# Expert weights' high parts made by ScalarE, one branch for unused slots on GpSimd, and fewer pads ahead of slot 3's rows

**Profiler page.** One profiled execution on the slowest core, in us unless ns is written; L12 is line 12 of the kernel. 1 busy time (PEld: TensorE's weight loads), 2 busy tenths in 40 slices (PEclk: granted clock), 3 DMA queues, 4 the chain that ended last, 5 costly groups with the idle time before them and its releaser, 6 DMA issues.

```text
span 1042.0 us, 20851 instructions
## 1 busy us (share of the span) xinstructions
PE 993.6 (95%) x6546; PEld 864.9 (83%) x6547; DVE 520.8 (50%) x1142; ACT 347.9 (33%) x651; POOL 457.3 (44%) x379
## 2 busy tenths in 40 slices
PE   4999999999999999999999999999899999999992
PEld 3888888888889899899898998997778888877781
DVE  5788888888846435435344353363413222231211
ACT  3777777777721111211211111112122222221210
POOL 4877887776302002113012021044547667575620
PEclk9999999999999999999999999998999999999997
DMA  7676556672453320200200200066697887878400
GB/s 250 225 242 230 180 179 236 234 261 63 111 181 90 111 61 1 75 17 21 71 0 30 60 0 30 1 242 233 203 361 240 279 268 247 297 247 264 144 32 20
DMA packets 62989, 157.28 MB, mean 151 GB/s; under 512 B 11102, under 2 KB 23518, under 8 KB 58720
## 3 DMA queue, kind: packets, MB, share of 16 engines
q1 hardware_dynamic: 43216, 80.35, 24.6%
q0 software_dynamic: 16992, 71.33, 18.9%
q10 hardware_dynamic: 2736, 5.00, 1.7%
HBM read 139.78 MB, written 18.19 MB: 152 GB/s over the span
## 4 chain that ended last, share of the span: by engine, by line
PE 72%; DMA 9%; issue 6%; POOL 2%; POOLq 2%; DVE 2%; ACT 1%; SPq 1%; DVEq 0%; ACTq 0%
PE psum L796 20%; PE psum L804 18%; PE psum L708 8%; PE psum L740 8%; DMA w_sb<-w_experts 7%; PE psum L722 7%; PE psum L947 4%; PE psum L927 4%; PE psum L865 1%; POOLq L656 1%; POOL w_sb L612 1%; DMA routed<-pad_rows 1%; PE psum L857 1%; POOL out L651 1%; PE psum L937 0%
## 5 line engine op out<-in xcount | busy, mean ns | idle before, releaser
L612 POOL TENSOR_TENSOR w_sb<-w_raw,w_sb 128x1024 f32 (+1 forms) x64 | 151.4, 2390 | 98.8 <-DMA w_sb<-w_experts 73.1
L1250 DVE TENSOR_TENSOR g<-psum,tanh 128x384 f32<-128x384 f32 x96 | 53.4, 557 | 204.9 <-ACT tanh L1049 204.9
L1049 ACT ACTIVATE tanh<-psum 128x384 f32<-128x384 f32 x96 | 47.2, 492 | 280.2 <-PE psum L796 280.2
L796 PE MATMUL psum<-x_hi,win_hi 128*128 128x384 f32 x384 | 132.4, 345 | 0.0
L796 PE MATMUL psum<-x_hi,win_lo 128*128 128x384 f32 x384 | 129.2, 336 | 0.0
L796 PE MATMUL psum<-x_lo,win_hi 128*128 128x384 f32 x384 | 128.9, 336 | 0.0
L927 PE MATMUL psum<-w_sb,xt_hi 128*128 (+1 forms) x368 | 120.3, 408 | 6.4 <-DVE xt_lo L1357 2.5
L991 ACT ACTIVATE prob<-psum,negmax 128x576 f32<-128x576 f32 x144 | 101.2, 740 | 57.1 <-DVE negmax L1162 57.1
L947 PE MATMUL psum<-w_sb,ht_hi 128*128 (+1 forms) x368 | 115.7, 395 | 4.5 <-DVE ht_lo L1363 3.3
L1179 DVE SCALAR_TENSOR_TENSOR prob<-psum,thr,prob 128x576 f32<-128x576 f32 x144 | 112.0, 815 | 13.2 <-ACT prob L991 4.8
L708 PE MATMUL psum<-klo,qst 128*128 128x288 f32 x320 | 102.1, 338 | 16.8 <-DVE qst L1214 12.4
(11 more groups left out here) (160 smaller groups left out, 1744.3 us busy)
## 6 DMA issues: line engine op xcount, KB each, us to landing
w_raw<-w_experts SPq DMA_DIRECT2D x64, 512.0 KB, 4.2
w_sb<-w_experts POOLq DMA_DIRECT2D x32, 1024.0 KB, 8.3
raw<-qk SPq DMA_DIRECT2D x16, 640.0 KB, 4.4
khi<-qk POOLq DMA_DIRECT2D x16, 640.0 KB, 6.9
qst<-qk POOLq DMA_DIRECT2D x16, 576.0 KB, 8.4
xr<-routed ACTq DMA_DIRECT2D x19, 257.0 KB, 5.0
raw<-q_packed SPq DMA_DIRECT2D x16, 288.0 KB, 6.2
x_t<-xpair SPq DMA_DIRECT2D x16, 288.0 KB, 2.2
```

Of the source, the lines that this page charges most:

```text
L612: pool.tensor_tensor(w_sb[:, columns(o + EW, CH)], raw_part[:, n * CH:n * CH + CH], w_sb[:, columns(o, CH)], ALU.subtract).then_inc(wlo_re ...
L796: last = pe.matmul(hps[f % 2], w[:, o:o + P], x[:, c, :], start=c == 0 and n == 0, stop=c == DC - 1 and n == 2)
```

**Timings so far.**

| | value |
|---|---|
| time, median of 3 runs | 1043.72 us (1040.44 to 1046.17) |
| profiled execution: time, span | 1043.61 us, 1042.0 us |
| TensorE matmul busy | 993.6 us (95%) |
| ScalarE busy, GpSimd busy, VectorE busy | 347.9, 457.3, 520.8 us |
| GpSimd subtraction of 128x1024 (L612) | 64, mean 2390 ns, 151.4 us |
| GpSimd idle ahead of them for high parts, expert stage | 73.1 us, 12 times |
| expert_hidden to expert_hidden, steady | 12.4 us |
| last matmul ends | 1024.1 us |
| granted clock 940 to 960 us; 760 to 940 us | 0.92; 1.00 |
| w_raw transfers, w_sb transfers | 64 of 512 KB, 32 of 1024 KB |

**Computes.**

```python
logits = x @ w_gate                       # x: 2304 x 512
e_idx = np.argmax(logits, axis=1)
gate_w = softmax(logits)[np.arange(N), e_idx]
eom = 1.0 / (1.0 + np.exp(-(x @ w_output_gate)))
for e in range(8):
    mask = e_idx == e
    h = np.maximum(x[mask] @ w1[e], 0.0)  # w1[e]: 512 x 1024
    ye = h @ w2[e]                        # w2[e]: 1024 x 512
    out[mask] = gate_w[mask, None] * eom[mask, e, None] * ye
```

**Modification.** ScalarE waits for the raw pieces, copies each into the high part of `w_sb` with `w_high`, and GpSimd's `split_lo` waits for these copies; the casting transfers of experts 2 to 7 are gone. GpSimd has one branch around the work of a slot, with the scatter first. SyncE loads slot 3's rows after three pads, and stores the five others after it without waiting for them; it also waits for the last output stores in GpSimd's place. VectorE makes `y_tok` ahead of `y_out`.

```diff
--- before.py
+++ after.py
@@ -228,10 +228,11 @@
         total_done, table_step, table_ready, pads_stored = sem("total_done"), sem("table_step"), sem("table_ready"), sems("pads_stored", 2)
 
         wraw_loaded, whi_loaded = [sems(f"w{n}raw_loaded", PIECES) for n in (1, 2)], [sems(f"w{n}hi_loaded", 2) for n in (1, 2)]
-        wlo_ready = sems("wlo_ready", 2)
+        wlo_ready, whi_made, high_step = sems("wlo_ready", 2), sems("whi_made", 2), sem("high_step")
+        all_stored = sem("all_stored")
         xr_loaded, xt_done, xthi_ready, xtlo_ready, meta_ready = sems("xr_loaded", 2), sem("xt_done"), sem("xthi_ready"), sem("xtlo_ready"), sem("meta_ready")
         h3_done, relu_ready, ht_done, hthi_ready, htlo_ready, y3_done = sem("h3_done"), sem("relu_ready"), sem("ht_done"), sem("hthi_ready"), sem("htlo_ready"), sem("y3_done")
-        y_scaled, yout_ready, y_stored = sem("y_scaled"), sem("yout_ready"), sems("y_stored", 2)
+        ytok_ready, yout_ready, y_stored = sem("ytok_ready"), sem("yout_ready"), sems("y_stored", 2)
         scatter_step = sem("scatter_step")
 
         block = whole.enter_context(nc.Block())
@@ -288,7 +289,7 @@
         LAST_OF_PAIR = (NK, GROUPS - 1)
         SUMS_AT = (2, 0)
 
-        FIRST_PADS = 2
+        FIRST_PADS = 3
         X_PARTS, QK_PARTS = 6, 32
 
         def load_x(engine, k):
@@ -418,7 +419,7 @@
                 sp.dma_start(routed[bass.ds(r, P), :], pad_rows[:, :]).then_inc(pads_stored[min(e // FIRST_PADS, 1)], 16)
 
             sp.wait_ge(pads_known, 1)
-            for e in range(FIRST_PADS + 1):
+            for e in range(FIRST_PADS):
                 pad(e)
             sp.wait_ge(pads_stored[0], 16 * FIRST_PADS)
             sp.wait_ge(scattered, 16 * BT * BLOCKS)
@@ -426,16 +427,19 @@
             sp.wait_ge(meta_ready, 1)
             sp.wait_ge(xt_done, 1)
             load_rows(sp, 2, 0)
-            for e in range(FIRST_PADS + 1, E):
-                pad(e)
-            sp.wait_ge(pads_stored[1], 16 * (E - FIRST_PADS))
             sp.wait_ge(meta_ready, 2)
             sp.wait_ge(xt_done, 2)
             load_rows(sp, 3, 1)
+            for e in range(FIRST_PADS, E):
+                pad(e)
             load_raw(1, 1, w2_raw, None)
             with sp.Fori(2, E) as e:
                 load_raw(e, 0, w1_raw, 0)
                 load_raw(e, 1, w2_raw, 1)
+            stored = [sp.value_load(table[0:1, T_OUT + s:T_OUT + s + 1], min_val=16, max_val=16 * SLOTS) for s in range(2)]
+            for s in range(2):
+                sp.wait_ge(y_stored[s], stored[s])
+                sp.sem_inc(all_stored, 1)
 
 
         @block.gpsimd
@@ -605,9 +609,12 @@
 
                 raw_part = w1_raw if part == 0 or isinstance(e, int) and e == 0 else w2_raw
                 for n in pieces:
-                    if n % (PIECES // 2) == 0:
-                        pool.wait_ge(whi_loaded[part][n // (PIECES // 2)], 16 * e + 16)
-                    pool.wait_ge(wraw_loaded[part][n], 16 * e + 16)
+                    if isinstance(e, int):
+                        if n % (PIECES // 2) == 0:
+                            pool.wait_ge(whi_loaded[part][n // (PIECES // 2)], 16 * e + 16)
+                        pool.wait_ge(wraw_loaded[part][n], 16 * e + 16)
+                    else:
+                        pool.wait_ge(whi_made[part], PIECES * e + n + 1)
                     o = s * EH + (2 * part * EW + n * CH)
                     pool.tensor_tensor(w_sb[:, columns(o + EW, CH)], raw_part[:, n * CH:n * CH + CH],
                                        w_sb[:, columns(o, CH)], ALU.subtract).then_inc(wlo_ready[part], 1)
@@ -657,34 +664,22 @@
 
             def tile(i, s):
 
-                incoming = taken(i)
-                with pool.If(incoming > 0):
-                    pool.wait_ge(h3_done, 2 * i + 2)
-                    load_hi(incoming, incoming % 2, 0)
-                if s is not None:
-                    with pool.If(used > i - 1):
-                        scatter_out(i - 1, s)
+                with pool.If(used > i - 1):
+                    scatter_out(i - 1, s)
+                    incoming = taken(i)
+                    with pool.If(incoming > 0):
+                        split_lo(incoming, incoming % 2, 0)
                     half_in = taken(i - 1)
                     with pool.If(half_in > 0):
-                        pool.wait_ge(y3_done, i)
-                        load_hi(half_in, half_in % 2, 1)
-                with pool.If(incoming > 0):
-                    split_lo(incoming, incoming % 2, 0)
-                if s is not None:
-                    with pool.If(half_in > 0):
                         split_lo(half_in, half_in % 2, 1)
 
             pool.wait_ge(table_ready, 2)
             used = pool.value_load(table[0:1, T_USED:T_USED + 1], min_val=E, max_val=SLOTS)
-            tile(0, None)
             with pool.Fori(0, (SLOTS - 1) // 2) as j:
                 tile(2 * j + 1, 0)
                 tile(2 * j + 2, 1)
             with pool.If(used > SLOTS - 1):
                 scatter_out(SLOTS - 1, 0)
-            stored = [pool.value_load(table[0:1, T_OUT + s:T_OUT + s + 1], min_val=16, max_val=16 * SLOTS) for s in range(2)]
-            for s in range(2):
-                pool.wait_ge(y_stored[s], stored[s])
 
 
         @block.tensor
@@ -940,7 +935,7 @@
             def expert_down(i):
                 w = expert(i, 1)
                 pe.wait_ge(htlo_ready, 2 * i + 2)
-                wait(pe, y_scaled, i)
+                wait(pe, yout_ready, i)
                 for f in range(EC):
                     o = w + (2 * EW + f * D)
                     for n, (h, lo) in enumerate(((ht_hi, 0), (ht_hi, EW), (ht_lo, 0))):
@@ -1123,6 +1118,20 @@
                 act.wait_ge(meta_ready, i - 1)
                 load_rows(act, i, s)
 
+            def w_high(i, part):
+
+                e = act.value_load(table[0:1, columns(T_LOAD + i, 1)], min_val=0, max_val=E - 1)
+                with act.If(e > 0):
+                    if part == 0:
+                        act.wait_ge(h3_done, 2 * i + 2)
+                    else:
+                        act.wait_ge(y3_done, i + 1)
+                    for n in range(PIECES):
+                        act.wait_ge(wraw_loaded[part][n], 16 * e + 16)
+                        act.sem_inc(high_step, 1)
+                        act.activation(w_sb[:, columns(e % 2 * EH + (2 * part * EW + n * CH), CH)],
+                                       (w1_raw, w2_raw)[part][:, n * CH:n * CH + CH], ACT.Copy).then_inc(whi_made[part], 1)
+
             x_hi_part(0)
             gate_exponentials(BLOCKS - 1)
             relus(0)
@@ -1140,18 +1149,24 @@
             relus(2)
             x_hi_part(3)
             next_rows(5, 1)
+            for part in range(2):
+                act.sem_inc(whi_made[part], 2 * PIECES)
+            w_high(1, 0)
+            w_high(2, 0)
             h_hi_part(2)
+            w_high(1, 1)
             with act.Fori(0, (SLOTS - 3) // 2) as j:
                 for s in (1, 0):
                     i = 2 * j + 4 - s
                     with act.If(used > i):
                         relus(i)
-                    with act.If(used > i + 1):
-                        x_hi_part(i + 1)
-                    with act.If(used > i + 3):
-                        next_rows(i + 3, 1 - s)
-                    with act.If(used > i):
+                        with act.If(used > i + 1):
+                            x_hi_part(i + 1)
+                        with act.If(used > i + 3):
+                            next_rows(i + 3, 1 - s)
+                        w_high(i, 0)
                         h_hi_part(i)
+                        w_high(i - 1, 1)
 
 
         @block.vector
@@ -1364,11 +1379,11 @@
 
             def scale_y(i, s):
 
-                dve.wait_ge(y3_done, i + 1)
                 dve.wait_ge(meta_ready, i + 1)
                 wait(dve, y_stored[s % 2], 8 * (i - s % 2))
-                dve.tensor_scalar(y_out[s % 2][:, :], y3, meta[s][:, 1:2], None, ALU.mult).then_inc(y_scaled, 1)
-                dve.tensor_copy(y_tok[s % 2][:, :], meta[s][:, 0:1]).then_inc(yout_ready, 1)
+                dve.tensor_copy(y_tok[s % 2][:, :], meta[s][:, 0:1]).then_inc(ytok_ready, 1)
+                dve.wait_ge(y3_done, i + 1)
+                dve.tensor_scalar(y_out[s % 2][:, :], y3, meta[s][:, 1:2], None, ALU.mult).then_inc(yout_ready, 1)
 
             capture(0, 0)
             gate_choice(BLOCKS - 1)
```

**Effect.** New time over old: 0.9967, so close to no change.

The change takes 1040.47 us (median of 20 runs, 1039.16 to 1043.47) where the kernel before takes 1044.26 us (20 runs, 1040.44 to 1049.99). The ratio is 0.9967, with a 95% interval of 0.9954 to 0.9979: 3.8 us faster, where 9.8 us were forecast.

A forecast was written before the change was run, and what follows sets the result against it. TensorE was taken to bound the expert stage, so only its waits and the two ends could give time: 2.1 + 1.3 + 1.4 + 1.5 + 3.5 = 9.8 us, so 1034 us, range 1029 to 1041 us.

The forecast's parts named there:

- a wait for weights: Expert stage: GpSimd's 2.1 us w_sb wait goes, and with it the 1.3 us from the 0.92 clock stretch after it.
- a late output: Expert stage: GpSimd's late scatter, which held y_out and ht_lo once, gives 1.4 us.
- the start: Slot 3's rows, which waited 9.00 us for the pads, come early; 1.5 us taken, as ScalarE still waits for all pads.
- the end: After the last scatter: no table loads for unused slots, the store lands near 1031.5 us, 3.5 us saved.
- The step that failed: ScalarE ahead of h_hi_part: four copies, about 4.9 us, fit inside 6.8 us plus some 3.5 us of slack.
- its way to be slower: Copies slow or waiting for raw pieces: h_hi some 2 us late for six experts, about 1050 us; slower by over 0.5%: 0.07.
- such a stretch: Expert stage: the stretch at 0.92 clock following the 2.1 us w_sb wait was thought to go too, giving 1.3 us.
- The warning that the pads share the queues with the raw weights: Start: ScalarE still waits for all pads ahead of relus(2), and these share queues with earlier raw weights; gain taken as 1.5 us.
- that term: End: the last store lands about 4.4 us after its issue, near 1031.5 us, behind the 3.5 us saved.

**Why the prediction was wrong at the entry, and its sum of gains right by luck.**

The prediction was 1034 us, 9.8 us faster: 3.4 us at a wait for weights, 1.4 us at a late output, 1.5 us at the start, 3.5 us at the end. The change measured 3.8 us faster (1044.26 to 1040.47 us), near the upper end of the range of 1029 to 1041 us. Below, the entry is the stretch from slot 1's `transpose_h` (TensorE's transposes of h) to slot 3's, the middle from there to slot 22's, the last, and the end what follows.

**The main cause.** ScalarE's program has `w_high(2, 0)`, the copies of expert 2's first weights, ahead of `h_hi_part(2)`, which makes `ht_hi`, the high part of slot 2's transposed hidden values. This is the one place where the raw pieces have not landed yet. ScalarE takes its work in order, so `ht_hi` of slot 2 stood behind 6.4 us of waiting for transfers and 4.2 us of copies, and TensorE behind it; the entry took 37.18 us in place of 28.81. With the two calls exchanged and nothing else, the kernel took 1033.05 us in place of 1040.47, and its entry 29.02 us; the kernel before, run beside it, took 1042.98 us. In a pair in which ScalarE's wait for the pads was moved too, so that the layer ahead started alike, the place of this one call was worth 7.6 us of the entry (36.66 against 29.06 us), and 8.0 us of the time (1041.16 against 1033.13 us).

**The step that failed.** The prediction said: "four pieces take about 4.9 us, inside the 6.8 us between h3_done and ht_done plus some 3.5 us of slack". That priced the copies and not what they wait for. The copies were even cheaper, 1.04 us each (median of 48), and for the later experts the step holds, as TensorE is busy for all of the 233 us from 783 to 1016 us. At the entry, the four pieces were issued behind the pads and the second half of expert 1, 413 GB/s went through the transfer engines from 764 to 768 us, and the last was there at 772.2 us. For slot 2's second layer to begin at 768.82 us as before, `ht_hi` would have had to begin by about 766.8 us (768.82 less the 2.04 that lie between the two in the changed kernel); it began at 773.14. The copies alone would, by an estimate from the changed kernel's timeline, have been done just in time: ScalarE was free at 762.56 us, and four copies take 4.24 us. So the 6.3 us by which `ht_hi` was late are the 6.4 us of waiting. The room was smaller than 6.8 us there, too: in the kernel before, slot 2's first layer ended at 759.63 and its transposes of h at 761.86 us, 2.2 us, as slot 1's second layer, which lies between the two for later slots, had run already. The prediction had waiting for raw pieces as its way to be slower, but as 2 us at each of six experts; it was 8 us at one. The change moved a wait from GpSimd, where nobody had stood right behind it (11.9 us for raw weights in the trace before), to an engine that TensorE waits for.

**The lower clock.** TensorE was busy for 1.60 of the 4 us from 760 to 764 us and for 1.55 of those from 772 to 776 us, and in the windows of 4 us behind these the granted clock was 0.50 and 0.60 of its full 2.4 GHz. So a wait of 2.45 us for `ht_lo`, the low part of the same values, was followed by a layer of 7.18 us in place of 5.59. The prediction counted such a stretch among the gains (1.3 us after a wait of 2.1 us at 937 us; by the trace 1.8 us) and none among the risks. The Trainium skill, "TensorE: Matmul & The Clock Gate", in its Part 1, says that the throttled state is the default and activity releases it; the trace agrees, with matmuls at half speed behind both pauses and at full speed again later in the same layers. Not every pause is followed by it: with the call and the wait for the pads both moved, the clock stayed at 1.00 behind a pause of 1.54 us.

**The start.** It was to give 1.5 us by slot 3's rows, which now wait for three pads. The rows did come earlier, but no one could use them: ScalarE was held by the other pads until 760.5 in place of 757.1 us. The warning that the pads share the queues with the raw weights was right. With SyncE's new order of pads, rows and raw weights alone, put into the kernel before, the entry was 0.7 us longer, not 1.5 us shorter; that kernel was still faster than before (1039.23 against 1042.98 us, by barely more than the noise), by 3.8 us in the middle.

**The middle.** 4.8 us were forecast (2.1, 1.3 and 1.4) and 6.1 us came, since TensorE has no wait left there. The slot with the wait for weights gave 4.0 us (16.37 to 12.40 us) where 3.4 were forecast, and the rest 2.1 us where 1.4 were. That these waits would go was right. That the high parts from ScalarE were all of it is not shown: SyncE's new order alone took 3.8 us off the middle and GpSimd's branch alone 2.3 us, each with GpSimd's first scatter 2 to 3 us earlier, so these gains are not added up, and no run has the high parts alone.

**The end.** 3.5 us were forecast and 5.0 us came; GpSimd's branch alone, put into the kernel before, took 5.5 us off the end. The prediction let the end be set by the landing of the last store, 4.4 us after its issue. That is the median of all 23 stores of the kernel before, most of them issued beside the weights' transfers; its last three, issued after 1000 us, landed in 2.7 us (their median), as the last three do in the changed kernel. So that term was 1.7 us too long, which is about the whole difference.

**The sum.** With the one call moved, the kernel is 9.9 us faster than the kernel before beside it (1033.05 against 1042.98 us), almost the 9.8 us of the forecast. That is luck: by its trace the start gave nothing where 1.5 us were forecast, and the middle and the end gave 6.2 and 5.0 us where 4.8 and 3.5 were. Most of the gain needs little of the change. With GpSimd's branch alone the kernel took 1035.54 us in the same set of runs (1031.73 to 1040.35), by its median less than with the whole change as it was made, and all the rest, with the call moved, is worth 2.5 us more.

**What to carry to other kernels.**

When work moves to another engine, find for each instance what it waits for and what stands behind it in that engine's program; the steady state can be free and the first instance dear. A wait is free only where no one stands right behind it in the same engine's program, and a matmul engine that is made to pause can pay again in clock, as here with 1.6 us in one layer. Unused work at the end of a kernel costs what sticks out behind the landing of the last store: here 5.5 of the 9.0 us between the last scatter and GpSimd's wait for the stores. And run the small parts of a change alone: here one branch gave more, by the medians, than the whole.

**What the runs showed of the hardware.**

A copy of 128x2 elements on VectorE took up to 9.59 us, where the shortest took 0.16. The row of VectorE's copy of `meta` in the changed kernel (ns min/median/max) and, of the same kernel, timeline rows of 840 to 860 us:

```profile
L1368 DVE COPY meta<-xr x23: 156/259/9592, 713.9 to 995.7; 128x2 f32<-128x2 f32 x23
```

```profile
847.11 9.57 DVE L1368 COPY meta<-xr 128x2 f32<-128x2 f32 x1
856.59 0.68 DVE L1372 TENSOR_TENSOR xt_lo<-psum,xt_hi 128x512 fp32r<-128x512 f32 x1
```

```profile
847.21 9.43 POOL L619 TENSOR_TENSOR w_sb<-w_raw,w_sb 128x1024 f32 x4
```

It ends with GpSimd's four subtractions beside it (856.68 and 856.64 us), while `xt_lo` and `y_out`, which read PSUM, kept 0.7 us throughout. The Trainium skill, "GPSIMD Engine Reference", Specifications, has GpSimd's SBUF interfaces shared with VectorE, with contention for instructions in a 2-port mode or with two SBUF inputs. This copy has one SBUF input, so by that row it would be in a 2-port mode; the times agree with contention, and the mode is not shown by any run here. In the kernel before the longest copy took 2.30 us, less than one subtraction (2.39 us), and one that began at 764.63 us, beside four subtractions from 762.30 to 771.77 us, took 0.17 us. So a copy is not always held for the whole row of subtractions; what decides it wasn't tried. It cost nothing in the middle, where TensorE never waited. Yet `xt_lo`, which stood behind the copy, ends at 857.27 us, and the layer that uses it begins at 857.56: 0.3 us are left there.
